# Rank read and probabilities moved in two queues, and the opening's transposes of w_out spread over three PSUM banks

### What does this kernel compute?

```python
p_packed = softmax(p @ k.T / 8) @ v           # 8 batches, 8 heads, 32 packed rows
x = softmax(q @ p_packed.T / 8) @ p_packed    # 4608 tokens x 512
h = x @ w_in                                  # 512 -> 1024
solu = h * softmax(h)
x = layernorm(solu) * g_ln @ w_out            # 1024 -> 512
logits = x @ w_gate                           # 8 experts
e = argmax(logits)
out = softmax(logits)[e] * (relu(x @ w1[e]) @ w2[e])
```

### Which lines change?

`turn_out` writes to banks 5, 5, 2, 3, 5, 2, 5, 5 in place of bank 5 for all eight, with other waits. The opening's queues of ScalarE, VectorE and TensorE are put in another order: `max_h`, `exp_h`, `solu` of tiles 0 and 1 stand ahead of several `center`, `out_t` and `out_hi`. In the loop VectorE reads the rank right behind `solu`, in place of behind `row_sum` and `a_lo`; for the tile that names the leading expert it copies the counts out of PSUM first. GpSimd does `probs` ahead of `first_lo`. At the border to the experts `z_turn`, `read_rank` and `rank` of the last tiles change places.

```diff
         def row_tile(t):
 
             return t - 3 if t > 2 else None
+
+        def out_t_ps(k):
+
+            return ps[:, (5, 5, 2, 3, 5, 2, 5, 5)[k], :]
 
         def batch_in(c, s):
             return s ^ (c % 2)
...
                     po.wait_ge(first_lo_done, NCH)
                     nc.gpsimd.memset(small[:, 63:64], 0.0).then_inc(expert_lo_done, NCH)
                 factor(t - 1)
-                if 0 <= t - LAST < NCH:
-                    first_lo(t - LAST)
                 if (t + 1) % TPP == MIXED:
                     other_batch(t + 1)
                 if there(t + 1):
                     probs(t + 1)
+                if 0 <= t - LAST < NCH:
+                    first_lo(t - LAST)
                 if r is not None:
                     place(r)
                     scatter_y(r)
...
                 act.wait_ge(out_turned, k + 1)
                 act.wait_ge(in_lo_done, 4)
                 nc.scalar.activation(w_out_t[:, :, k * P:(k + 1) * P],
-                                     b_ps.rearrange("p (a b) -> p a b", a=KD),
+                                     out_t_ps(k).rearrange("p (a b) -> p a b", a=KD),
                                      ACT.Copy).then_inc(out_t_act, 1)
 
             def gates(h):
...
             out_t(0)
             exp_s(1)
             out_t(2)
+            exp_h(0)
+            a_hi(1)
+            out_t(4)
             out_hi(0)
-            exp_h(0)
+            z_hi(0)
+            squares(0)
             out_hi(1)
-            out_t(4)
-            a_hi(1)
-            squares(0)
-            z_hi(0)
+            out_t(6)
+            exp_s(2)
             out_hi(2)
-            out_t(6)
+            exp_h(1)
             out_hi(3)
-            exp_s(2)
             gates(0)
             gates(1)
-            exp_h(1)
+            squares(1)
             gate_hi()
             k_exp(HP)
-            squares(1)
             a_hi(2)
             k_et(HP)
             copy_y(0)
...
                 dve.wait_ge(out_turned, k + 1)
                 dve.wait_ge(in_lo_done, 4)
                 nc.vector.tensor_copy(w_out_t[:, :, k * P:(k + 1) * P],
-                                      b_ps.rearrange("p (a b) -> p a b", a=KD)).then_inc(out_t_dve, 1)
+                                      out_t_ps(k).rearrange("p (a b) -> p a b", a=KD)).then_inc(out_t_dve, 1)
 
             def center(k):
                 dve.wait_ge(out_raw_in[k // 2], 16)
...
                 nc.vector.scalar_tensor_tensor(rk_hot[:], rk[:], 1.0, hot[:], ALU.mult, ALU.mult,
                                                accum_out=tok[:, 5:6]).then_inc(rank_summed, 1)
 
+            def lead_seen():
+
+                dve.wait_ge(lead_counted, 1)
+                nc.vector.tensor_copy(lead_s[:], g_ps[:, RK0 + E:RK0 + 2 * E]).then_inc(lead_seen_kept, 1)
+
             def lead():
 
-                dve.wait_ge(lead_counted, 1)
-                seen = g_ps[:, RK0 + E:RK0 + 2 * E]
-                nc.vector.tensor_reduce(lead_f[:, 0:1], seen, AX.X, ALU.max).then_inc(lead_chain, 1)
+                dve.wait_ge(lead_seen_kept, 1)
+                nc.vector.tensor_reduce(lead_f[:, 0:1], lead_s[:], AX.X, ALU.max).then_inc(lead_chain, 1)
                 dve.wait_ge(lead_chain, 1)
-                nc.vector.scalar_tensor_tensor(lead_k[:], seen, lead_f[:, 0:1], rev[:],
+                nc.vector.scalar_tensor_tensor(lead_k[:], lead_s[:], lead_f[:, 0:1], rev[:],
                                                ALU.is_equal, ALU.mult).then_inc(lead_chain, 1)
                 dve.wait_ge(lead_chain, 2)
                 nc.vector.tensor_reduce(lead_f[:, 1:2], lead_k[:], AX.X, ALU.max).then_inc(lead_chain, 1)
...
             max_s(1)
             out_t(1)
             center(0)
+            sum_s(1)
             center(1)
-            sum_s(1)
+            max_h(0)
+            out_t(3)
             center(2)
-            out_t(3)
-            max_h(0)
-            center(3)
-            center(4)
             solu(0)
             row_sum(0)
             a_lo(1)
+            out_t(5)
+            center(3)
+            first_z_lo(0)
+            center(4)
             center(5)
-            out_t(5)
             max_s(2)
             center(6)
+            max_h(1)
+            center(7)
             out_t(7)
-            center(7)
-            first_z_lo(0)
-            max_h(1)
+            sum_s(2)
+            solu(1)
+            row_sum(1)
             gate_weights()
             gate_center()
-            sum_s(2)
             gate_lo()
-            solu(1)
-            row_sum(1)
             k_max(HP)
             a_lo(2)
             k_sum(HP)
...
                 if v is not None:
                     m_lo(v, 0)
                 solu(t)
+                if r is not None and t < NT - 1:
+                    read_rank(r)
+                if r == LEAD:
+                    lead_seen()
                 if v is not None:
                     m_lo(v, 1)
                 row_sum(t)
...
                     a_lo(t + 1)
                 else:
                     e_x_lo(0)
-                if r is not None:
+                if u is not None:
+                    k_sum(u)
+                if t < NT - 1:
+                    z_turn(t)
+                else:
                     read_rank(r)
                 if r == LEAD:
                     lead()
-                if u is not None:
-                    k_sum(u)
-                z_turn(t)
+                if y_tile(t) is not None:
+                    take_logits(y_tile(t))
                 if t == NT - 2:
                     e_x_turn(0, x_first)
                     first_meta(0, x_first)
-                if y_tile(t) is not None:
-                    take_logits(y_tile(t))
                 if u is not None:
                     k_pp(u)
 
...
 
             lead_e = dve.value_load(lead_i[0:1, 0:1], min_val=0, max_val=E - 1)
             pick(NT - 3)
+            z_turn(NT - 1)
             z_lo(NT - 2)
-            read_rank(NT - 3)
             e_h_lo(0, 0)
             e_h_lo(0, 1)
+            read_rank(NT - 3)
             places()
             take_logits(NT - 2)
             pick(NT - 2)
...
                     pe.wait_ge(m_lo_done, 2)
                 if k % 2 == 0:
                     pe.wait_ge(out_raw_in[k // 2], 16)
-                if k >= 1:
-                    pe.wait_ge(out_t_act if k % 2 else out_t_dve, (k + 1) // 2)
+                if k == 1:
+                    pe.wait_ge(out_t_act, 1)
+                if k in (2, 3):
+                    pe.wait_ge(m_lo_done, 2 * HP)
+                if k == 4:
+                    pe.wait_ge(out_t_dve, 1)
+                if k == 5:
+                    pe.wait_ge(out_t_act, 2)
+                if k >= 6:
+                    pe.wait_ge(out_t_act, k - 3)
                 for d in range(KD):
-                    mm = nc.tensor.transpose(b_ps[:, d * P:(d + 1) * P], raw_out[:, k, d * P:(d + 1) * P], ident[:])
+                    mm = nc.tensor.transpose(out_t_ps(k)[:, d * P:(d + 1) * P], raw_out[:, k, d * P:(d + 1) * P], ident[:])
                 mm.then_inc(out_turned, 1)
 
             def out_mean(n):
...
                     pe.wait_ge(packed_lo, HP + 1)
                 wait(pe, rank_read, t - 4)
                 if t == LEAD + 5:
-                    pe.wait_ge(lead_known, 2)
+                    pe.wait_ge(lead_seen_kept, 1)
 
                 def keys(b, j, e):
                     u = (t // TPP) * HP + 2 * j + (e ^ b)
...
                 if t == 0:
                     pe.wait_ge(packed_lo, HP)
                     pe.wait_ge(keys_kept, HP)
+                    pe.wait_ge(out_t_dve, 3)
 
                 if unit_at(t) is not None:
                     pe.wait_ge(pack_exp_t, unit_at(t) + 1)
...
             for k in range(4, 6):
                 turn_out(k)
             turn_z(0)
+            turn_out(6)
             scores(2)
             up_hi(1)
             up_lo(1)
-            for k in range(6, KF):
-                turn_out(k)
+            turn_out(7)
             gates_by_expert(0)
             y_down(0, 0, 4, 0)
             gates_by_expert(1)
...
 
 
             e_up(0, 0, range(1))
+            e_up(0, 0, range(1, 2))
             rank(NT - 3)
-            e_up(0, 0, range(1, 2))
             y_down(NT - 2, 0, 24)
             e_up(0, 0, range(2, 4))
             rank(NT - 2)
```

More of the change, by code:

```diff
@@ L164, in moe_kernel @@
         lead_k = sb("lead_k", [P, E], F32)
+        lead_s = sb("lead_s", [P, E], F32)
         lead_i = sb("lead_i", [P, 2], I32)
@@ L299, in moe_kernel @@
             sem, ("lead_counted", "lead_chain", "lead_known", "experts_known"))
+        lead_seen_kept = sem("lead_seen_kept")
         counted, second_known, table_chain, meta_chain = map(
```

### What does the profiler show before the change?

How to read it: one execution, slowest core, us unless ns; L and a number is a source line. 1 busy time by engine, 2 the same in 40 slices (tenths; PEclk the granted TensorE clock), 3 DMA queues, 4 the chain that set the end, 5 groups by cost and what they waited for, 6 DMA issues and landing times.

```text
span 931.0 us, 19709 instructions
## 1 busy us (share of the span) xinstructions
PE 888.7 (95%) x6476; PEld 818.4 (88%) x6477; DVE 550.2 (59%) x1418; ACT 417.7 (45%) x897; POOL 455.8 (49%) x724
## 2 busy tenths in 40 slices
PE   5979999999999999989998999999999999999998
PEld 3558788888888888889988999999999999999995
DVE  2664777776677767769786473373645554433630
ACT  2643555555555556546554132352534344223521
POOL 4241344445445445446673266545555656554552
PEclk9989999999999999999999999999999999999999
DMA  8602545566555563367773162153444445110111
GB/s 343 213 12 69 166 142 167 162 193 193 158 162 166 164 192 116 123 183 215 189 190 126 50 233 56 48 179 95 137 134 136 141 136 146 51 49 29 41 52 34
DMA packets 91024, 125.53 MB, mean 135 GB/s; under 512 B 47888, under 2 KB 68560, under 8 KB 90960
## 3 DMA queue, kind: packets, MB, share of 16 engines
q1 hardware_dynamic: 79216, 95.52, 33.3%
q0 software_dynamic: 11744, 29.22, 10.8%
HBM read 87.85 MB, written 36.85 MB: 134 GB/s over the span
## 4 chain that ended last, share of the span: by engine, by line
PE 82%; issue 6%; DVE 6%; ACT 3%; POOL 1%; DMA 1%; SPq 0%; POOLq 0%; ACTq 0%; DVEq 0%
PE ps L1948 22%; PE ps L1971 21%; PE ps L1895 13%; PE ps L1857 8%; PE ps L1866 4%; PE ps L1829 3%; PE ps L1764 2%; PE ps L1784 2%; PE ps L1739 2%; ACT hbuf L860 2%; PE ps L1987 1%; PE ps L1748 1%; DVE m_odd L1164 1%; PE ps L1791 1%; PE ps L1698 1%
## 5 line engine op out<-in xcount | busy, mean ns | idle before, releaser
L1895 PE MATMUL ps<-w_out,zr 128*128 128x264 f32 (+1 forms) x1728 | 233.1, 288 | 1.0 <-ACT zr L879 1.0
L1895 PEld LDWEIGHTS ps<-w_out,zr 128*128 128x128 f32 x1728 | 218.5, 189 | 15.8 <-issue 11.4
L1948 PE MATMUL ps<-xr,W 128*128 128x288 f32 x1536 | 207.8, 296 | 0.0
L1948 PEld LDWEIGHTS ps<-xr,W 128*128 128x128 f32 x1536 | 205.4, 189 | 0.0
L1971 PE MATMUL ps<-hT,W 128*128 128x288 f32 x1440 | 194.5, 295 | 0.0
L1971 PEld LDWEIGHTS ps<-hT,W 128*128 128x128 f32 x1440 | 192.8, 188 | 0.1
L683 POOL DMA_INDIRECT out<-yb,idx_s x135 | 139.6, 1034 | 35.6 <-issue 31.3
L1441 DVE SCALAR_TENSOR_TENSOR hT<-ps,hT 128x288 fp32r<-128x288 f32 x128 | 56.7, 454 | 112.4 <-ACT hT L998 112.3
L1005 ACT ACTIVATE yb<-yt,gate_s 128x128 f32<-128x128 f32 x135 | 41.2, 389 | 151.2 <-DVE yt L1448 151.2
L998 ACT ACTIVATE hT<-ps 128x288 fp32r<-128x288 f32 x128 | 50.3, 406 | 87.7 <-PE ps L1948 87.5
L593 POOL TENSOR_TENSOR small<-half 128x1 f32<-128x1 f32 x63 | 21.4, 339 | 137.6 <-ACT yb L1005 127.9
(11 more groups left out here) (251 smaller groups left out, 1369.2 us busy)
## 6 DMA issues: line engine op xcount, KB each, us to landing
raw_x<-w_exp SPq DMA_DIRECT2D x40, 512.0 KB, 5.1
z_blocks<-zt SPq DMA_DIRECT2D x34, 512.0 KB, 2.8
z_in<-z_blocks SPq DMA_DIRECT2D x136, 128.0 KB, 3.3
vb<-v_t SPq DMA_DIRECT2D x16, 640.0 KB, 6.3
x_raw<-y_sorted POOLq DMA_DIRECT2D x64, 146.2 KB, 3.3
kb<-k_t SPq DMA_DIRECT2D x16, 576.0 KB, 5.4
qb<-q_t SPq DMA_DIRECT2D x144, 64.0 KB, 3.9
raw_e<-w_exp SPq DMA_DIRECT2D x8, 512.0 KB, 4.8
```

Source lines behind the costliest of these rows:

```text
L1895: mm = nc.tensor.matmul(ps[:, 4 + c, 0:cols], zr[:, a, k * P:(k + 1) * P], w_out[:, b, k, c, 0:cols], start=(n == 0), stop=(n == 3 * KF - 1))
L1948: mm = nc.tensor.matmul(ps[:, c % UB, 0:TW], W[:, a, k * F + c * P:k * F + (c + 1) * P], xr[:, b, k, :], start=(a + b + k == 0), stop=(b = ...
```

### What were the times without the change?

| | |
|---|---|
| profiled execution, its own time | 932.84 us |
| its span | 931.0 us |
| TensorE (PE) busy | 888.7 us, 95% |
| VectorE (DVE), ScalarE (ACT), GpSimd (POOL) busy | 59%, 45%, 49% |
| granted TensorE clock, mean | 0.993 |
| `max_h`, L1216 DVE, mean of one | 1223 ns |
| `exp_h`, L860 ACT, mean of one | 1117 ns |
| `solu`, L1221 DVE, mean of one | 1201 ns |

### What was predicted before the run?

The prediction took TensorE, busy 95% of the span, to bound the kernel, with gains only from its waits in the first 510 us: 935 - 4 (opening) - 10 (loop), about 921 us, range 914 to 929.

### Faster or slower?

New time over old: 0.9892, so faster.

The changed kernel takes 924.59 us (median of four runs, 924.35 to 925.21) against 935.23 us before (932.74 to 935.43): a ratio of 0.9892, 95% interval 0.9876 to 0.9908, or 10.6 us less. The profiled execution took 924.35 us, with a span of 922.5 us and a mean granted clock of 0.990. TensorE is busy as long as before (888.2 us against 888.7), so the 8.5 us between the two spans are TensorE's idle time.

The account below looks back on a forecast made before the run.

Parts of the forecast that it names:

- the border to the experts: Between the loop and the experts: reordering counted as nothing, its z transpose coming later and its rank earlier.
- the experts: The part after the loop: claimed the same before and after, so no gain there.
- the rank read: In the loop: moved earlier, it removes ten waits on the rank (6.4 us) and the leading expert's (1.6 us).
- the way to 940 us: Loop: 0.4 us more in VectorE's chain per tile, 13 us lost if TensorE waits in all 33; slower had chance 0.04.
- The probabilities: In the loop: put ahead of GpSimd's low parts, they remove three waits of 4.4 us in all.
- The opening: Before the loop: z transposes 3.5 us earlier, key transposes' wait up to 0.8 us less; 4 us taken in all.
- the prediction's sum: Tile 0's opening: maximum, exponential and product in one go, 1.2 + 1.1 + 1.2 us, transposes starting near 52.5 us.
- up to 0.8 us: In the opening: tile 1's product ahead of the gate's weights takes this from the 1.26 us before the key transposes.
- 2.4 us for new waits: In the loop: of 12.4 us of removed waits only 10 counted, as some would turn up as other waits.

### Why the prediction came near, and where its sum was off

The prediction was 921 us, 14 us less than before; measured were 924.59 us, 10.6 us less. The direction and the main cause were right; the terms of the sum were mis-sized, one too small, the others too large, and the losses that it set against them too small. By the two profiles the change brought 3.47 us up to tile 2, of which some 1.4 are luck of the clock, and 6.58 us from tile 2 to tile 35; it lost 1.55 us at the border to the experts; and the experts took 405.15 us both times. The prediction had 4, 10, nothing and nothing.

**The main cause is the rank read.** VectorE now reads the rank right behind the SoLU product, so that the scores of the next tile, which write the same PSUM bank, no longer wait for it. With this part alone the kernel took 921.37 us against 932.83, a ratio of 0.9882 (0.9846 to 0.9919): as much as the whole change, 0.9892 (0.9876 to 0.9908). By span times mean clock, an estimate that the clock disturbs less, it is 10.0 us, and the whole change 11.4. The prediction took 8 us for it (6.4 us of waits on the rank, 1.6 us on the leading expert) and named as the way to 940 us that the read would hold VectorE's chain back in every tile; no wait on the low parts of the weights or on the low part of the up-projection's operand came up in the trace.

**That term was too small, in part because a recorded wait is less than its price.** With the rank read alone the ten waits brought 8.20 us from start to start, for 6.4 recorded, and the leading expert 1.77 for 1.6. Two tiles took 24.44 us in place of 25.34, 0.90 us less, for a recorded idle time of 0.67. Groups of matmuls overlap: the next one starts 2.01 us behind the start of one that is recorded as 2.17 us long, and a wait takes that overlap too. The Trainium skill, "TensorE: Matmul & The Clock Gate", section "Step-by-step: what each phase is for", says that the end of one matmul overlaps the filling of the next; the rows agree, 0.16 us here, by records whose ends are modelled. Against these 9.97 us stands a new wait for z, 1.25 us; another 1.65 us of the gain between tiles 2 and 35 came from the clock, which fell to 0.55 behind a wait of 2.86 us on the probabilities in the kernel before and stayed at 1.00 behind the same wait, 2.69 us, with the rank read alone. That part is not in the prediction's mechanism, and no run shows what decided it.

**The probabilities were worth 3.3 us, not 4.4.** With GpSimd's order alone changed, the ratio was 0.9965 (0.9945 to 0.9985). The three waits on the probabilities went, and with the longest of them a fall of the clock worth some 1.7 us, which the prediction did not count; but TensorE met loads of queries in the same tiles, 2.4 us.

**The opening was to bring 4 us and brought 2.1** (ratio of the opening alone 0.9978, 0.9952 to 1.0005, so that not even its sign is sure). The prediction let the z transposes of tile 0 start as soon as the product was done, 3.5 us earlier; from the up-projections on they came only 1.4 us earlier. The product itself was done at 53.27 us, 0.6 us later after the up-projections than by the prediction's sum. The step it missed stands in the diff: the sixth block of w_out is now transposed into bank 2, where the z transposes go, so these wait for the block's copy, and VectorE had that copy behind the product, the row sum and a low part. TensorE waited 3.74 us there at once, and 4.43 us in three waits in the old order. With that copy put ahead of the product the wait fell to 2.29 us and the transposes started 1.47 us earlier. Most of the rest was lost before the gate's product, which started only 0.28 us earlier: the seventh block's transposes now stood ahead of the next scores, and the product waited 2.23 us for VectorE's copy of the eighth block, 0.88 us before. The half clock from 54 to 60 us was the same in both orders. What the opening did gain came behind that product: a wait of 0.72 us for the turned gate weights went, and the one before the key transposes fell from 1.26 to 0.31 us. The prediction had named this last one, with up to 0.8 us.

**What the sum gave back was too small.** The three parts alone add up to 11.0 + 3.3 + 2.1 = 16.4 us, the whole change to 10.1 by its ratio (10.6 by the medians). The intervals are wide, but span times clock says the same: 10.0 + 2.3 + 2.7 = 15.0 against 11.4. So does the stretch from tile 2 to tile 35: 10.68 + 3.63 + 0.30 = 14.61 us for the parts, 6.58 for the whole. The prediction allowed 2.4 us for new waits. The traces name two takers:

- Loads of queries. TensorE, coming sooner, found them not yet landed: 4.8 us in two waits. SyncE issues them behind the z store and 512 KB of expert weights, and GpSimd's loads of the first expert's rows began at the same 457.26 us; the last load of queries took 8.28 us for a median of 3.8. The Trainium skill, "DMA: Bandwidth & Descriptors", section "Issuing engines are not separate DMA queues", says that transfers of all issuing engines share the same 16 DMA engines; the DMA share of 1.18 in that stretch fits, but no run tells GpSimd's share in the delay from SyncE's. Behind the longer wait of 2.80 us the clock fell to 0.51. With each load of queries one place earlier in the queue both waits went, and tiles 2 to 35 took 388.57 us in place of 395.86: the stretch is then 13.87 us shorter than before, close to the parts' 14.61, which count the fall of the clock at 412 to 416 us twice. The total could not confirm the size: its ratio of 0.9855 (0.9809 to 0.9902) overlaps that of the whole change, and by span times clock it is 2.7 us.
- The border to the experts, which the prediction counted as nothing. VectorE now turned the last tile's z behind the pick of an earlier tile's expert, 3.82 us after the product that it turns and not 1.91. TensorE waited 2.36 us for z, then ran the next product in 7.54 us in place of 6.01, with the clock down to 0.54. Two older waits there, 1.02 and 1.40 us, went. From the last up-projections to the experts' first product the changed kernel took 35.90 us, 1.55 us more than before; with the transpose back in the loop 32.80. In the total this too is within the spread, 0.6 us by span times clock.

What stays open is the exact size of the opening's gain and of these two losses in the total, and what decides whether the clock falls behind a wait: the runs of one kernel differ by up to 10.7 us (opening alone), and their mean clock with them. The stages come from one profile of each kernel.

### What carries over to other kernels?

Where an engine that bounds the kernel waits often and briefly on one small read, move that read ahead of the work that nobody waits for; price it by the distance from one start to the next with and without the wait, since the recorded idle time leaves out the lost overlap. When TensorE is sped up, look at once at the loads that the next tiles need and at what is queued ahead of them: their slack shrinks by what was gained up to there. Compare two kernels stage by stage, by the starts of the same product, since in the total the clock's luck can hide several microseconds. When a buffer is moved to a new bank, list who else writes that bank, and where its reader stands in its own queue.

### What did the runs show of the hardware?

- The same instruction order got different clocks from run to run. With the same opening, one profile had half clock at 54 to 62, 66 to 68 and 84 to 88 us, another only around 58 to 60 us; ten runs of the opening alone spread from 927.18 us (mean clock 0.994) to 937.87 us (0.984). In the product of span and mean clock these two differ by 1.3 us (919.8 and 921.1).
- In the kernel before, the ten waits of up to 0.7 us left the clock at 1.00. Of the changed kernel's five waits over 2 us behind the first 12 us, four (3.74, 2.03, 2.80 and 2.36 us) were followed by stretches around 0.50, and one (2.23 us, at 65.33) by none. The same wait of 2.23 us was followed by 0.50 in the opening alone, and a wait of 2.69 us with the rank read alone (at 404.99) by 1.00.
- A wait of TensorE cost more from start to start than its recorded idle time: 8.20 us for 6.4 over ten waits.
- Loads of 64 KB issued behind a store and a load of 512 KB each landed up to 8.28 us after their issue, where their median is 3.8 us.
